# Two and two in place of four in a row: where DVE makes the low pieces of expert weights

## What was changed

`split_low` takes the pieces that it is to make. At the end of a tile's turn it makes two of the four; the other two come in the next turn, after the six logit products and before hid_lo. The question whether an expert ended is asked again for them. In the last tile the w2 pieces that were split at the start of the second layer are made behind hid_lo.

```diff
-FIRST, LATER = range(2), range(2, E)
+FIRST, SECOND, LATER = range(2), range(2, HALF_PIECES), range(2, E)
...
-            def split_low(half, n, slot):
-
-                for i in range(HALF_PIECES):
+            def split_low(half, n, slot, pieces=range(HALF_PIECES)):
+
+                for i in pieces:
...
-                def split_after(half, j, planned=layer):
+                def split_after(half, j, pieces=range(HALF_PIECES), planned=layer):
 
                     n = dve.value_load(next_expert[0:1, planned, bass.ds(j, 1)], min_val=0, max_val=2 * E - 1)
                     with dve.If(n > 0):
-                        split_low(half, n, (n % 2) * SLOT)
+                        split_low(half, n, (n % 2) * SLOT, pieces)
 
                 if layer == 0:
                     split_low(0, 0, 0)
                 else:
                     split_after(0, rest + 2, planned=0)
-                    split_after(1, rest + 1, planned=0)
...
-                split_after(0, 0)
+                split_after(0, 0, FIRST)
...
                     if not isinstance(j, int):
                         next_logits(j - 2, LATER)
+                    split_after(0, j - 1, SECOND)
+                    if not isinstance(j, int):
+                        split_after(1, j - 2, SECOND)
                     hT_out(j)
                     if last:
+                        split_after(1, j - 1, FIRST)
+                        split_after(1, j - 1, SECOND)
                         next_logits(j - 1, range(E))
                         return
                     next_logits(j - 1, FIRST)
-                    split_after(0, j)
-                    split_after(1, j - 1)
+                    split_after(0, j, FIRST)
+                    split_after(1, j - 1, FIRST)
```

## The computation

```python
def _moe2_ref(x, w_gate, w1, w2):           # N, D = 2304, 512; E, F = 8, 1024
    logits = x @ w_gate
    expert_idx = np.argmax(logits, axis=1)
    ...
    for e in range(E):
        mask = expert_idx == e
        ...
        xe = x[mask]
        h = np.maximum(xe @ w1[e], 0.0)
        ye = h @ w2[e]
        out[mask] = gate_w[mask, None] * ye
    return out

def reference(**kwargs):
    ...
    x = _moe_ref(x=x, **moe_kwargs)         # the same, with a sigmoid output gate as well
    return _moe2_ref(x=x, **moe2_kwargs)
```

## The kernel as it stood

| what | value |
|---|---|
| time, median of 3 | 859.58 us |
| profiled execution | 862.33 us, span 860.7 us, mean granted clock 0.912 |
| TensorE (PE) busy | 745.9 us, 87% |
| DVE busy | 501.3 us, 58%, 984 instructions |
| ACT busy | 348.4 us, 40% |
| w_lo pieces (L780, DVE) | 128 of 1220 ns |
| hid_lo (L929, DVE) | 44 of 1225 ns, one a tile |
| logit products (L940, DVE) | 168 of 720 ns, the first layer's tiles alone |

### Its profile

The page is one execution under the profiler, slowest core; times in us unless marked ns, Lnnn a source line. Parts: engine busy times, 40 slices in busy tenths (PEclk is TensorE's granted clock), DMA queues, the critical chain, the costliest instruction groups (busy, mean ns, idle before and its releaser), DMA issues. The chain is left out here.

```text
span 860.7 us, 16066 instructions
## 1 busy us (share of the span) xinstructions
PE 745.9 (87%) x4833; PEld 607.1 (71%) x4834; DVE 501.3 (58%) x984; ACT 348.4 (40%) x466; POOL 184.7 (21%) x203
## 2 busy tenths in 40 slices
PE   3578898984499998999898997399999999999993
PEld 2457677874378877878776875268888888888872
DVE  5567565652875888778878785861343631564210
ACT  2345453343252454445544444112434643565311
POOL 1455563440011101111111110001211211222111
PEclk9879785796589999999999999569999999999998
DMA  9968821246393355444555360151154551653110
GB/s 170 174 133 178 172 72 53 59 158 243 123 332 120 134 165 200 134 146 146 174 191 180 113 207 30 52 188 38 47 219 143 180 183 37 213 179 113 38 37 16
DMA packets 101285, 118.13 MB, mean 137 GB/s; under 512 B 63231, under 2 KB 67839, under 8 KB 101120
## 3 DMA queue, kind: packets, MB, share of 16 engines
q1 hardware_dynamic: 90256, 88.22, 35.4%
q0 software_dynamic: 7200, 22.55, 7.3%
q10 hardware_dynamic: 3792, 6.87, 2.2%
HBM read 100.58 MB, written 18.09 MB: 138 GB/s over the span
## 5 line engine op out<-in xcount | busy, mean ns | idle before, releaser
L780 DVE TENSOR_TENSOR w_lo<-staged,w_hi 128x1024 f32 (+1 forms) x128 | 148.1, 1220 | 38.4 <-ACT w_hi L592 37.4
L1210 PE MATMUL psum<-w_hi,hid_hi 128*128 128x512 f32 x352 | 142.2, 404 | 7.5 <-DVE hid_lo L929 6.4
L1210 PE MATMUL psum<-w_hi,hid_lo 128*128 128x512 f32 x352 | 138.4, 393 | 0.0
L1210 PE MATMUL psum<-w_lo,hid_hi 128*128 128x512 f32 x352 | 137.8, 391 | 0.0
L1187 PE MATMUL psum<-w_hi,x_hi 128*128 128x512 f32 x352 | 118.1, 417 | 16.4 <-DVE x_lo L923 15.9
L592 ACT ACTIVATE w_hi<-staged 128x1024 f32 (+1 forms) x128 | 124.7, 1049 | 13.9 <-issue 10.4
L929 DVE TENSOR_TENSOR hid_lo<-psum,hid_hi 128x1024 fp32r<-128x1024 f32 x44 | 53.9, 1225 | 125.9 <-ACT hid_hi L640 123.7
L640 ACT ACTIVATE hid_hi<-psum 128x1024 fp32r<-128x1024 f32 x44 | 45.1, 1026 | 194.0 <-PE psum L1197 194.0
L1187 PE MATMUL psum<-w_lo,x_hi 128*128 128x512 f32 x352 | 113.1, 403 | 0.0
L940 DVE CUSTOM_DVE_ANT_0 psum<-y_sb,wg 128x512 f32<-128x512 f32 x168 | 110.6, 720 | 4.1 <-issue 4.1
L1187 PE MATMUL psum<-w_hi,x_lo 128*128 128x512 f32 x352 | 112.4, 401 | 0.0
(11 more groups left out here) (178 smaller groups left out, 918.1 us busy)
## 6 DMA issues: line engine op xcount, KB each, us to landing
staged<-in_moe_w SPq DMA_DIRECT2D x128, 512.0 KB, 5.1
y_rows<-y_sb POOLq DMA_DIRECT2D x22, 256.0 KB, 2.3
v<-in_v SPq DMA_DIRECT2D x8, 576.0 KB
x_rows<-x_out ACTq DMA_DIRECT2D x18, 256.0 KB, 3.3
q_raw<-in_q SPq DMA_DIRECT2D x16, 256.0 KB, 5.0
k_raw<-in_k SPq DMA_DIRECT2D x16, 256.0 KB, 4.9
v_win<-in_v SPq DMA_DIRECT2D x28, 140.0 KB
wg<-in_w_gate_t ACTq DMA_DIRECT2D x1, 2048.0 KB, 7.6
```

The costliest lines, as they stand in the source:

```text
L780: w.tensor_tensor(w_lo[:, at], staged[:, c * PIECE:(c + 1) * PIECE], w_hi[:, at].bitcast(F32), ALU.subtract).then_inc(lo_done[half], 1)
L1210: ins = m.matmul(psum[:, 5, :], x[:, i, :], wt[:, o:o + DM], start=(i == 0 and x is hid_hi and wt is w_hi), stop=(i == KF - 1 and x is hid ...
```

## A guess before measuring

DVE was taken to set the pace beside TensorE in the first layer's loop. Added questions, 37 us, plus about 2 for second pauses, less a few of TensorE's slack, gave about +36 us: 895 us, range 877 to 911.

## On the chip

The kernel now needs 2.6% more time.

The changed kernel takes 882.24 us (881.31 to 882.87) against 860.86 us before (medians of five runs each): slower, ratio 1.0256, 95% interval 1.0234 to 1.0278. The profiled execution took 882.87 us, with a span of 881.2 us.

A forecast was written before the change was run, and what follows sets the result against it.

The forecast's parts named there:

- DVE sets the pace in the first layer's loop: First layer's tile loop: DVE sets the pace beside TensorE, which waits for x_lo nine times, 12.2 us in all.
- the pauses ahead of DVE's splits: First layer's loop: pauses of 1.52 and 2.43 us before splits are DVE asking whether an expert ends, not waits for ACT.
- a question costs 0.91 us when nothing covers it: Ahead of hid_lo: two added questions right behind a wait cost 1.8 us a tile, 37 us over some 20 tiles.
- moving the pieces themselves costs nothing: First layer's loop: half of each split goes between the logits and hid_lo; the pieces are only moved, no cost counted.
- the sum: Whole kernel: 37 us for questions, about 2 for second pauses, less a few from TensorE's slack, about +36 us.
- the second layer is free: Second layer: no logits there, so the added questions fall into time that DVE has free; no cost counted.

## Looking back

### Why the prediction was right: in the loop the questions cost, the pieces don't

The main cause: on every turn of the first layer's loop (a turn is one tile's) DVE now asks twice more whether an expert ends. A question is a register load from `next_expert` with its address arithmetic, a range check and a branch. The two new ones come right after DVE has waited for its last logit product, when it has nothing left to run, and ahead of hid_lo, the low part of the tile's hidden values, for which TensorE then waits. Two such questions alone, even without their branches and with no piece moved, made the old kernel 881.4 us, as slow as the change with 882.2 us (before: 859.7 and 860.9 in the same series). The same two put behind hid_lo, so that DVE computes it while they are asked, cost nothing: 861.1 us. The change with its second pieces and their questions put behind hid_lo took 865.9 us (before: 858.8).

**That DVE sets the pace in the first layer's loop: right.** Over 15 turns its work is the same before and after (165.9 and 165.6 us busy), its idle time grew from 36.1 to 56.4 us, and the turns grew by the same 20.3 us.

**That the pauses ahead of DVE's splits, which the profile puts down to ACT, are DVE's own questions: right.** The sequencer's records show 169 register loads in place of 84. In a turn with no second pieces to make, DVE stands 1.95 us ahead of hid_lo, and two register loads with their arithmetic and branches fill that gap. In the kernel before, the release that the profile names for such a pause ("ACT w_hi") had come about 2 us before the split began. The pause holds one thing that the prediction didn't name, some 0.4 us of the split's own set-up (437.82 to 438.24); in the difference of two pauses, from which the 0.91 us were taken, it falls out.

**That a question costs 0.91 us when nothing covers it: right in a turn without second pieces, too dear elsewhere.** The forecast was +1.82 us on some 20 turns, and +36 us in all; the kernel became 21.4 us slower. The two questions did cost 1.95 - 0.12 = 1.83 us where no piece was to be made. But where the question for the first weight matrix (w1) was answered yes, the one for the second (w2) ran beside the pieces, and one was paid. And the pause at the end of each turn became 0.25 to 0.37 us shorter, which I had not foreseen. The 18 turns became 19.0 us longer, or 1.05 each. In the first of them TensorE still set the pace (busy for all of the 42.2 us that three turns took before): the first three turns together became 1.3 us shorter, and the 15 behind them took 20.3 / 15 = 1.35 us more each.

**That moving the pieces themselves costs nothing: right in the loop.** Moving 1.3 us of logit products ahead of hid_lo in every turn, with no question added, made the kernel before faster, 850.5 us, though hid_lo then started 1.3 us later. The pieces that the change moves were not run without their questions, so for them it rests on the equal busy time and on this run.

**What the sum left out.** The last tiles and the start of the second layer lost 6.5 us. There DVE has no steady flow of work (in both kernels it stands some 4.1 us for one tile's output), TensorE waits for hid_lo, and what stands ahead of hid_lo is paid: the last second pieces (2.28 us), which the kernel before had made by then, with the two questions before them (2.19 us), and then two more questions (1.97 us). TensorE's waits for hid_lo there grew from 3.8 to 7.2 us. Against that the stretch up to the first layer, whose code the change doesn't touch, was 5.2 us shorter in the profile after than in the one before; over all the profiles of this study it ranged from 224.7 to 234.0 us, and why was not tried. The forecast of 895 us was 13 us high, within its range of 877 to 911.

**That the second layer is free: right.** From its second tile's x_lo, the low part of the tile's input, to the end it took 283.5 us before and 283.2 after, with as many questions more. It has no logit products and no wait of DVE for them, and the questions lie in time in which DVE waits for ACT's high parts anyway (the profile puts 144.8 us of DVE's idle time there down to such waits before, and 134.2 after).

Two places of the Trainium skill bear on this. The page "Advanced Engine Details and Errata", section "Sequencer Loop", says that control instructions run in the sequencer, while instructions for the engine go into a queue. The trace agrees: behind a 1.22 us hid_lo two questions without branches showed 0.28 us, and 1.43 us behind the wait for the logits. The section "Control Flow Timing" of the same page of the Trainium skill gives about 108 ns for a compare-and-branch; here its record took 56 ns in the median (43 to 83), and the sequencer's next record began 84 ns after its start (median) where the split followed and 206 ns where it was skipped. So the measurement decides, and the dear part is the register load (305 ns) and the arithmetic (190 ns).

### What to carry to other kernels

Here a question on data cost DVE 0.72 us without its branch, and 0.91 us with a branch that skipped the work, when the engine's last instruction before it had to be waited for; behind a 1.2 us instruction of the same engine it was nearly free. So before splitting a conditional piece of work in two, count the questions and look at what the engine runs while each is asked. If an engine sets the pace, compare its busy time over the same turns: equal work and more idle time says that order or control is the cost, not the work. And look in the trace whether an added test is still there: a condition that the given range rules out left no branch here.

### What the runs showed of the hardware that was not expected

The first register load of a group of questions was slower in the loop of the kernel before. There, with one group a turn, two loads from 435.7 to 438.4 us:

```profile
L949 DVEq TENSOR_LOAD <-next_expert x2: 299/440/581, 435.9 to 437.1; - x2
```

After, with two groups a turn, two loads at the same place of a turn, 445.6 to 447.9 us:

```profile
L949 DVEq TENSOR_LOAD <-next_expert x2: 301/302/304, 445.9 to 446.7; - x2
```

That is 0.28 us, about as much as the pauses at the end of a turn became shorter (0.25 to 0.37 us) in the kernels that asked twice a turn. It is tempting to say that a load is slow when the last one lies long ago, but the runs rule that out. With all logit products ahead of hid_lo, and one group of questions a turn as before, loads came up to 13 us after the last and still took 0.30 us; three loads from 405 to 420 us of that run, the last of them 13.2 us after the one before it:

```profile
L949 DVEq TENSOR_LOAD <-next_expert x3: 299/303/315, 404.9 to 418.9; - x3
```

With the two questions alone ahead of hid_lo, loads 10.8 us after the last took 0.30 to 0.31 us, where loads of the kernel before took 0.58 us 9.2 us after the last. And the kernel after has a load of 0.52 us that came 3.6 us after the last (at 505.1). What makes a load slow stays open.

TensorE's granted clock fell with its longer waits: 1.00 over the 15 turns before, 0.95 after, where it was at half of full speed (1.2 GHz) for 20 us in all, in four stretches. Since DVE was idle there only while its sequencer was at questions, the splits' set-up and the loop's own turn, this is taken to follow from the loss and not to cause it; that was not tried apart.
